# Splitting parts of the first token block and of the first output weights at other places in the order of two engines

## The chip, the cores and the metric

The kernel runs on one core of a Trainium2 chip. The metric is the device time of one execution in microseconds (us), as the median of several executions.

## The reference

Three layers follow one another, all in float32:

- Attention over 4 batches, 8 heads, 576 positions and a head size of 64, each position seeing itself and the 127 before it, with a linear bias by distance.
- A first feed-forward layer over the 2304 tokens:

```python
h = x @ w_in                                   # 512 -> 1024
e = np.exp(h - np.max(h, axis=-1, keepdims=True))
solu = h * e / (np.sum(e, axis=-1, keepdims=True) + 1e-09)
mu, var = np.mean(solu, -1), np.mean((solu - mu) ** 2, -1)
x2 = (solu - mu) / np.sqrt(var + 1e-06) * g_ln @ w_out   # 1024 -> 512
```

- A second, gated one:

```python
g, val = x2 @ w_gate, x2 @ w_val               # 512 -> 1536 each
out = (g / (1 + np.exp(-g)) * val) @ w_out2    # 1536 -> 512
```

## The kernel before

**Number format.** Each float32 operand of a matmul is split into a high part (a rounded copy, made on ScalarE) and a low part (operand minus high part, made on VectorE or GpSimd). A product is then three matmuls: high by high, high by low, low by high (`PASSES`). So `xs_hi`/`xs_lo` are the parts of the activations of the second layer, `w_hi`/`w_lo` of its gate and value weights, `wo_hi`/`wo_lo` of its output weights and `lot_hi`/`lot_lo` of the gated values. A low part is written over its operand.

**Stages.** Attention and the first layer go tile by tile, 18 tiles of 128 tokens (`TILES`), in `step(t, ...)`; step t does the scores of tile t + 1, the attention and hidden product of tile t, and the statistics, `normalise` and transposes of tile t - 1. In the last steps (t = 16, 17, 18) work of the next stage is put among them at places written out by hand with `is_at`.

**Second layer, gates and values.** The tokens are three blocks of 768 (`BLOCKS`), the 1536 gated columns twelve chunks of 128. `ORDER` lists the 36 pairs of chunk and block, n = 0 to 35; `LAST` is 35. Each such period computes a gate chunk and a value chunk by a seven-product scheme of the Strassen kind: of a 2 by 2 partition of activations and weights, four blocks and four sums (or differences) of them are multiplied. The operands of x are called slots, `X_ORDER[0]` is the order in which block 0's seven are split and used: A11, S3, S2, A22, A12, S1, S4. The S slots are sums that GpSimd makes. TensorE's order in `period(n)`, six matmuls each: product 1 (A11), product 7 (S3), product 3 of period n - 1 (`product_3`, S4), then product 6 (S2, "the T2 product"), 4 (A22), 2 (A12) and 5 (S1). Several of these add into a bank that another engine has to copy first:

- `keep_p1(n)`, `keep_p7(n)`, `keep_p16(n)` on ScalarE copy a bank to memory. Product 6 waits for the first, 4 for the second, 5 for the third.
- `gate_b(n)`, `gate_a(n)`, `val_b(n)` on VectorE add a bank to such a copy. `gate_b` waits for product 4 and `keep_p16`, `gate_a` for product 2, `val_b` for product 5. Product 3 waits for `val_b`.
- `sigmoid(n)` on ScalarE waits for both gates, `silu(n)` on VectorE for the sigmoid; then come `st_b(n)` and `st_a(n)`, the product with the value halves. `st_a(n)` waits for product 3.

GpSimd meanwhile forms sums of weights and of stored values (`w_sums_part`, `pair_sums`, `wo_sums_part`).

**Second layer, output.** `out_product(g, p)` is product g (of 7 by 3 blocks) for half p of the rows, with six chunks of three matmuls. A product reads three lots (768 columns each), chunk c lot c // 2. `OPS` is 21. The first of these products shares the banks with the last periods: TensorE does some of its chunks, then `product_3(LAST)`, then the others. It waits for `wo_done`, which `wo_lo_part(0)` raises, and for `lot_done`, once per lot, which counts `lot_lo_part` in order.

**What sets the order.** Every engine runs its list in program order and stops at a wait. On ScalarE a period is `keep_p1`, `keep_p7`, `extra(n, 0)`, `keep_p16`, `extra(n, 1)`, `sigmoid`, `extra(n, 2)`, where `extra` holds the high parts of coming weights and lots. On VectorE it is `st_a(n - 1)`, `gate_b`, `gate_a`, `val_b`, `silu`, `st_b`, with low parts in between in some periods. `wo_hi_part(0)` waits for product 3 of period 33 besides, since it is written where parts of block 1 lay; `wo_hi_part(1)` waits for sums that GpSimd makes. `xs_lo_part` waits for the same slot's high part and, for all but S4, for all of the block's sums. All engines' copies through `copy` have one line in the profile, L798; the matmuls of all gate and value products have L620, those of the output products L780, GpSimd's sums L1480.

Of the kernel before, what the change touches and what calls it, by code (L numbers as in the profile page):

```python
# [33 lines left out]
TILES = TOK // P  # L34
# [18 lines left out]
LAST = len(ORDER) - 1  # L53
# [8 lines left out]
CHUNKS2 = C2 // 2  # L62
# [20 lines left out]
def layers_kernel(nc, first_d, early_d, qk_d, v_d, wa_d, wb_d, wo_d, gain_d, const_d, out_d):  # L83
    x2_d = nc.dram_tensor("x2_scratch", (P, CM, TOK), F32, kind="Internal").ap()
    u_d = nc.dram_tensor("unit_scratch", (BLOCKS, 7, LOTS, P, 2, HALF), F32, kind="Internal").ap()
    with ExitStack() as ctx:
# [214 lines left out]
        def is_at(value, n):  # L301
            return isinstance(value, int) and value == n
# [207 lines left out]
        def _(pe):  # L510
# [272 lines left out]
                if chunks[-1] == CHUNKS2 - 1:  # L783
                    last.then_inc(op_ready(g)[0], 1)

            out_product(0, 0, range(0, 3))
            product_3(LAST)
            out_product(0, 0, range(3, CHUNKS2))
            out_product(0, 1)
            for g in range(1, OPS):  # L790
                for p in range(2):
# [4 lines left out]
        def _(act_e):  # L796
# [122 lines left out]
            def step(t, odd, gx, att, cur, prev, ahead):  # L919
                f = 0 if odd else 2  # L920
                spare = isinstance(t, int) and t >= TILES
                if att:
                    copy_prev(t + 1, 0, 1 - odd)
                if ahead:
                    split_qk(t + 2, 0, odd)
                if cur:
                    x_hi_part(t, odd)
                if att:
                    exp_scores(t + 1, 0)
                if is_at(t, TILES):  # L930
                    for slot in X_ORDER[0][1:5]:
                        xs_hi_part(0, slot)
                if is_at(t, TILES + 1):
                    for slot in X_ORDER[1][:3]:
                        xs_hi_part(1, slot)
                if is_at(t, TILES + 2):
                    for slot in X_ORDER[1][3:5]:
                        xs_hi_part(1, slot)
                copy_x2(gx, f, spare)
                if is_at(t, TILES):  # L940
                    keep_p1(0)
                    xs_hi_part(0, X_ORDER[0][5])
                    keep_p7(0)
                    xs_hi_part(0, X_ORDER[0][6])
                    keep_p16(0)
                    normalise(t - 1, 1 - odd)
                    for lot in (1, 2):
                        w_hi_part(1, lot)
                if is_at(t, TILES + 1):
                    sigmoid(0)  # L950
                if is_at(t, TILES + 2):
                    for slot in X_ORDER[1][5:]:
                        xs_hi_part(1, slot)
                if is_at(t, TILES - 2):
                    for lot in (1, 2):
                        w_hi_part(0, lot)
                if att:
                    copy_prev(t + 1, 1, 1 - odd)
                if prev and not is_at(t, TILES):
                    normalise(t - 1, 1 - odd)  # L960
                if is_at(t, TILES - 1):
                    act_e.wait_ge(x_done, TILES)
                    xs_hi_part(0, X_ORDER[0][0])
                if att:
                    exp_scores(t + 1, 1)
                if ahead:
                    split_qk(t + 2, 1, odd)
                if prev:
                    ln_hi(t - 1, 0, 1 - odd, gx + 1)
                if cur:  # L970
                    exp_hidden(t, odd)
                if prev:
                    ln_hi(t - 1, 1, 1 - odd, gx + 1)
                copy_x2(gx, f + 1, spare)
                if is_at(t, TILES - 3) or is_at(t, TILES - 2):
                    w_hi_part(t - TILES + 3, 0)
# [45 lines left out]
            def extra(n, place):  # L1022
# [9 lines left out]
                for c in range(W_BUFS, C2):  # L1032
                    if n == LAST_OF[c - W_BUFS] + (3 if c > 3 else 2):
                        w_hi_part(c, place)
                if n == LAST - 1 and place:
                    wo_hi_part(place - 1)
                    if place == 2:
                        lot_hi_part(0)
                if n == LAST:
# [55 lines left out]
        def _(dve):  # L1095
# [145 lines left out]
            def step(t, odd, gx, att, cur, prev, ahead):  # L1241
# [2 lines left out]
                    find_max(t + 1, 0)  # L1244
                if cur:
                    x_lo_part(t, odd)
                if is_at(t, TILES):
                    for slot in X_ORDER[0][:3]:
                        xs_lo_part(0, slot)
                if prev:  # L1250
                    find_stats(t - 1, 1 - odd)
                    scale_variance(t - 1, 1 - odd)
                if att:
                    invert_sums(t + 1, 0)
                if is_at(t, TILES):
                    for slot in X_ORDER[0][3:]:
                        xs_lo_part(0, slot)
                if att:
                    select_own(t + 1, 1, 1 - odd)
                    find_max(t + 1, 1)  # L1260
                if cur:
                    max_hidden(t, 0, odd)
                if att:
                    invert_sums(t + 1, 1)
                if cur:
# [2 lines left out]
                    unfold(t + 1, 0)  # L1268
                if prev:
                    ln_lo(t - 1, 0, 1 - odd, gx + 1)  # L1270
                if cur:
                    make_solu(t, odd)
                if att:
# [74 lines left out]
            for n in range(1, LAST + 1):  # L1348
# [3 lines left out]
                    st_a(n - 1)  # L1352
                if n == 4:
                    xs_lo_part(2, X_ORDER[2][0])
                if n == LAST:
                    lot_lo_part(1)
                    lot_lo_part(2)
                gate_b(n)
                gate_a(n)
                if n == 5:  # L1360
# [1 line left out]
                if n == 4:  # L1362
                    xs_lo_part(2, X_ORDER[2][1])
                val_b(n)
                if n == 4:
                    for slot in X_ORDER[2][2:6]:
                        xs_lo_part(2, slot)
# [2 lines left out]
                if n == 4:  # L1370
                    st_a(n)
                if n == LAST - 1:
                    wo_lo_part(0)
                    lot_lo_part(0)
            st_a(LAST)
            wo_lo_part(1)
            for k in range(LOTS, 2 * LOTS):
# [305 lines left out]
```

## Time and profile before

| | |
|---|---|
| time, median of 3 executions | 727.16 us (726.68 to 727.82) |
| the profiled execution, its own time | 726.93 us |
| its span in the trace | 725.1 us |
| TensorE busy, matmuls | 714.0 us (98%), 4752 matmuls |
| TensorE busy, weight loads | 683.7 us (94%) |
| VectorE busy | 480.8 us (66%) |
| ScalarE busy | 414.5 us (57%) |
| GpSimd busy | 385.9 us (53%) |
| granted TensorE clock, mean | 0.999 of 2.4 GHz |

The span is the traced part of one execution, 1.8 us shorter than the time of that execution. Busy matmul time counts overlapping records once; two neighbours overlap, since one starts about 0.17 us behind the other and its record is 0.33 us long. All times in the rows below are microseconds from the start of the span, in the form: start, length, engine, line, operation, output<-inputs, shapes, count of merged instructions, and in brackets how long the engine was idle just before and what ended that. Engines are called PE (TensorE), PEld (its weight loads), DVE (VectorE), ACT (ScalarE), POOL (GpSimd) and SP.

### The profile page before, as it was taken

To read this page: it belongs to the slowest core of one execution; us is meant where nothing else is said; L and a number is where in the kernel's file an instruction comes from. 1 tells how busy PE (TensorE), PEld (TensorE's weight loads), DVE (VectorE), ACT (ScalarE), POOL (GpSimd) and SP (SyncE) were. 2 spreads that over 40 slices of the span, in tenths; PEclk is the share of its full clock that TensorE was granted. 3 is DMA by queue.
4 is the path that set the end of the run, shared out by engine and by line. 5 is a ranking of instruction groups with operands and counts; after the bars stand their busy time and mean duration, and the time that the engine had idled before them with its cause. 6 is when DMAs were issued, how large, how long until landed. Compare 5 with 4: busy or idle time off the path is not lost.

```text
span 725.1 us, 13271 instructions
## 1 busy us (share of the span) xinstructions
PE 714.0 (98%) x4752; PEld 683.7 (94%) x4752; DVE 480.8 (66%) x851; ACT 414.5 (57%) x847; POOL 385.9 (53%) x398
## 2 busy tenths in 40 slices
PE   8899999999999999999999999999999999999998
PEld 6778999999999999999999999999999999999998
DVE  3897777777777776666885656555556599754651
ACT  5898777777777776475534434343433388255340
POOL 2677444455444445874928958859576926400000
PEclk9999999999999999999999999999999999999999
DMA  8723354333333323034224242334336656795822
GB/s 328 241 99 146 124 196 140 123 120 126 116 124 144 123 73 116 15 117 146 77 106 135 95 163 81 133 104 153 105 106 240 233 201 231 246 402 198 265 87 87
DMA packets 49484, 109.92 MB, mean 152 GB/s; under 512 B 4000, under 2 KB 30496, under 8 KB 49440
## 3 DMA queue, kind: packets, MB, share of 16 engines
q1 hardware_dynamic: 49440, 109.33, 43.5%
q8 instruction: 27, 0.44, 0.2%
q14 instruction: 17, 0.14, 0.1%
HBM read 75.11 MB, written 34.21 MB: 151 GB/s over the span
## 4 chain that ended last, share of the span: by engine, by line
PE 92%; DVE 3%; DMA 2%; ACT 1%; issue 1%; SPq 1%; POOL 0%; DVEq 0%
PE banks L620 35%; PE banks L780 18%; PE banks L606 14%; PE banks L579 13%; PE banks L565 4%; PE banks L592 2%; PE banks L542 2%; PE banks L543 2%; PE banks L551 2%; DMA stage<-in_wa 1%; DMA early<-in_first 1%; ACT fold L825 1%; PE banks L529 1%; DVE xs_lo L1184 0%; DVE wo_lo L1200 0%
## 5 line engine op out<-in xcount | busy, mean ns | idle before, releaser
L620 PE MATMUL banks<-xs_hi,w_hi 128*128 128x384 f32 x504 | 168.9, 335 | 1.2 <-DVE v_sum L1222 0.8
L620 PE MATMUL banks<-xs_hi,w_lo 128*128 128x384 f32 x504 | 168.4, 334 | 0.0
L620 PE MATMUL banks<-xs_lo,w_hi 128*128 128x384 f32 x504 | 168.4, 334 | 0.0
L620 PEld LDWEIGHTS banks<-xs_hi,w_hi 128*128 128x128 f32 x504 | 94.6, 188 | 2.5 <-DVE v_sum L1222 1.3
L620 PEld LDWEIGHTS banks<-xs_lo,w_hi 128*128 128x128 f32 x504 | 94.6, 188 | 0.0
L620 PEld LDWEIGHTS banks<-xs_hi,w_lo 128*128 128x128 f32 x504 | 94.6, 188 | 0.0
L606 PE MATMUL banks<-lnt_hi,wout_hi 128*128 (+1 forms) x288 | 85.5, 297 | 0.0
L780 PE MATMUL banks<-lot_hi,wo_lo 128*128 128x384 f32 x252 | 84.2, 334 | 0.0
L780 PE MATMUL banks<-lot_hi,wo_hi 128*128 128x384 f32 x252 | 84.2, 334 | 0.0
L780 PE MATMUL banks<-lot_lo,wo_hi 128*128 128x384 f32 x252 | 84.2, 334 | 0.0
L798 ACT ACTIVATE g_sum<-banks 128x384 f32<-128x384 f32 x84 | 41.1, 491 | 71.0 <-PE banks L620 55.9
L606 PE MATMUL banks<-lnt_lo,wout_hi 128*128 (+1 forms) x288 | 81.4, 283 | 0.0
L606 PE MATMUL banks<-lnt_hi,wout_lo 128*128 (+1 forms) x288 | 81.4, 283 | 0.0
L1207 DVE TENSOR_TENSOR lot_lo<-lot_raw,lot_hi 128x768 fp32r<-128x768 f32 x63 | 61.7, 1035 | 21.9 <-ACT lot_hi L798 21.9
L1425 POOL TENSOR_TENSOR fold<-fold,pinv 128x512 f32<-128x512 f32 x36 | 37.5, 1040 | 58.8 <-DVE pinv L1116 58.8
L1401 POOL TENSOR_TENSOR k_lo<-qk_raw,kq 64x512 fp32r<-64x512 f32 x28 | 35.9, 1284 | 59.1 <-ACT kq L798 59.1
L1480 POOL TENSOR_TENSOR w_raw<-w_raw 128x256 f32<-128x256 f32 x48 | 40.4, 841 | 45.9 <-DMA w_raw<-in_wb 43.0
L1507 POOL TENSOR_TENSOR w_lo<-w_raw,w_hi 128x256 fp32r<-128x256 f32 x77 | 63.6, 860 | 0.6 <-ACT w_hi L798 0.6
L579 PE MATMUL banks<-win_hi,xt_hi 128*128 128x512 f32 x144 | 56.8, 394 | 2.5 <-issue 1.3
L798 ACT ACTIVATE lot_hi<-lot_raw 128x768 fp32r<-128x768 f32 x63 | 48.1, 837 | 17.6 <-DMA lot_raw<-unit_scratch 17.6
L606 PEld LDWEIGHTS banks<-lnt_hi,wout_hi 128*128 128x128 f32 x288 | 55.0, 191 | 2.6 <-issue 2.6
L825 ACT ACTIVATE fold<-fold,scaled 128x128 f32<-128x128 f32 x144 | 56.1, 391 | 1.2
(100 smaller groups left out, 1722.1 us busy)
## 6 DMA issues: line engine op xcount, KB each, us to landing
lot_raw<-unit_scratch SPq DMA_DIRECT2D x63, 384.0 KB, 4.9
qk_raw<-in_qk SPq DMA_DIRECT2D x28, 768.0 KB, 4.3
unit_scratch<-st_sums SPq DMA_DIRECT2D x18, 576.0 KB, 4.3
unit_scratch<-st_even SPq DMA_DIRECT2D x18, 384.0 KB, 2.5
unit_scratch<-st_odd SPq DMA_DIRECT2D x18, 384.0 KB, 3.2
w_raw<-in_wb SPq DMA_DIRECT2D x12, 512.0 KB, 4.6
v<-in_v SPq DMA_DIRECT2D x18, 256.0 KB, 2.6
x_scratch<-x_out SPq DMA_DIRECT2D x18, 256.0 KB, 2.7
```

Source lines behind the costliest of these rows:

```text
L565: last = mm(ps_x[HD * half:HD * (half + 1), c * P:(c + 1) * P], v[:, of_v, head * HD:(head + 1) * HD], of_p[:, g, 2 * pair + half, :], sta ...
L579: last = mm(ps_h[:, n, :], xt[l][:, odd, c, :], win[r][:, c, n * 512:(n + 1) * 512], start=c == 0 and k == 0, stop=c == CM - 1 and k == 2)
L606: last = mm(ps, wout1[l][:, c, f * P:(f + 1) * P], lnt[r][:, gx % 2, c, :], start=c == 0 and n == 0, stop=c == C1 - 1 and n == 2)
L620: last = mm(ps[n % 2], w_of[l][:, k * P:(k + 1) * P], x_of[r][:, k * HALF:(k + 1) * HALF], start=start and k == 0 and i == 0, stop=k == 1 ...
L780: last = mm(ps[p], w_of[l][:, c, p * P:(p + 1) * P], lot_parts[lot % RING][r][:, cols], start=start and c == 0 and i == 0, stop=c == CHUNK ...
L798: return nc.scalar.activation(out, in_, ACT.Copy)
L825: last = nc.scalar.activation(fold[:, g, i, :], fold[:, g, i, :], ACT.Exp, scale=HD ** -0.5, bias=scaled[:, g, i:i + 1], accum_out=psumrow ...
L1207: nc.vector.tensor_tensor(lo[:, :], lot_raw[k % RING][:, :], hi[:, :], ALU.subtract).then_inc(lot_done, 1)
L1401: nc.gpsimd.tensor_tensor(k_lo[k, g, :, odd, :], qk_raw[k, g, :, 2 * odd, :], kq[k, g, :, 3 * odd, :], ALU.subtract).then_inc(k_lo_done, 1)
L1425: nc.gpsimd.tensor_tensor(fold[:, g, :, :], fold[:, g, :, :], inv, ALU.mult).then_inc(probs_ready, 1)
L1480: last = nc.gpsimd.tensor_tensor(out[:, cols], one[:, cols], two[:, cols], op)
L1507: last = nc.gpsimd.tensor_tensor(w_parts[b][1][:, slot, :], w_raw[b][:, slot, :], w_parts[b][0][:, slot - 1, :], ALU.subtract)
```

## The change

No operation is added or removed, and no tile or transfer changes. Operations stand at other places of the order on three engines.

- **Block 0, ScalarE.** In step 17 the high parts of A11, S3, S2 and A22 are made together behind `normalise`, where only A11's was. In step 18 those of A12 and S1 are made first (before: S3, S2, A22, A12, with S1 behind `keep_p1(0)`).
- **Block 0, VectorE.** In step 17 A11's low part is made behind the first row maximum and S3's behind the first `ln_lo`. In step 18 the statistics of tile 17 come first, then the other five low parts (before: A11, S3 and S2 ahead of the statistics, four behind).
- **Output weights.** `wo_hi_part(0)` moves from `extra(34, 1)` to `extra(34, 0)`, ahead of `keep_p16(34)`; `wo_hi_part(1)` stays. `wo_lo_part(0)` moves from the end of VectorE's period 34 to between `st_a(33)` and `gate_b(34)`.
- **Lots.** The low part of lot 1 moves from behind `st_a(34)` to the end of period 34, and that of lot 2 from there to behind `val_b(35)`.
- **TensorE.** It does two chunks of the first output product ahead of `product_3(LAST)`, not three.

```diff
--- before.py
+++ after.py
@@ -783,9 +783,9 @@
                 if chunks[-1] == CHUNKS2 - 1:
                     last.then_inc(op_ready(g)[0], 1)
 
-            out_product(0, 0, range(0, 3))
+            out_product(0, 0, range(0, 2))
             product_3(LAST)
-            out_product(0, 0, range(3, CHUNKS2))
+            out_product(0, 0, range(2, CHUNKS2))
             out_product(0, 1)
             for g in range(1, OPS):
                 for p in range(2):
@@ -928,7 +928,7 @@
                 if att:
                     exp_scores(t + 1, 0)
                 if is_at(t, TILES):
-                    for slot in X_ORDER[0][1:5]:
+                    for slot in X_ORDER[0][4:6]:
                         xs_hi_part(0, slot)
                 if is_at(t, TILES + 1):
                     for slot in X_ORDER[1][:3]:
@@ -939,7 +939,6 @@
                 copy_x2(gx, f, spare)
                 if is_at(t, TILES):
                     keep_p1(0)
-                    xs_hi_part(0, X_ORDER[0][5])
                     keep_p7(0)
                     xs_hi_part(0, X_ORDER[0][6])
                     keep_p16(0)
@@ -960,7 +959,8 @@
                     normalise(t - 1, 1 - odd)
                 if is_at(t, TILES - 1):
                     act_e.wait_ge(x_done, TILES)
-                    xs_hi_part(0, X_ORDER[0][0])
+                    for slot in X_ORDER[0][:4]:
+                        xs_hi_part(0, slot)
                 if att:
                     exp_scores(t + 1, 1)
                 if ahead:
@@ -1032,8 +1032,9 @@
                 for c in range(W_BUFS, C2):
                     if n == LAST_OF[c - W_BUFS] + (3 if c > 3 else 2):
                         w_hi_part(c, place)
-                if n == LAST - 1 and place:
-                    wo_hi_part(place - 1)
+                if n == LAST - 1:
+                    if place != 1:
+                        wo_hi_part(place // 2)
                     if place == 2:
                         lot_hi_part(0)
                 if n == LAST:
@@ -1244,22 +1245,21 @@
                     find_max(t + 1, 0)
                 if cur:
                     x_lo_part(t, odd)
-                if is_at(t, TILES):
-                    for slot in X_ORDER[0][:3]:
-                        xs_lo_part(0, slot)
                 if prev:
                     find_stats(t - 1, 1 - odd)
                     scale_variance(t - 1, 1 - odd)
                 if att:
                     invert_sums(t + 1, 0)
                 if is_at(t, TILES):
-                    for slot in X_ORDER[0][3:]:
+                    for slot in X_ORDER[0][2:]:
                         xs_lo_part(0, slot)
                 if att:
                     select_own(t + 1, 1, 1 - odd)
                     find_max(t + 1, 1)
                 if cur:
                     max_hidden(t, 0, odd)
+                if is_at(t, TILES - 1):
+                    xs_lo_part(0, X_ORDER[0][0])
                 if att:
                     invert_sums(t + 1, 1)
                 if cur:
@@ -1268,6 +1268,8 @@
                     unfold(t + 1, 0)
                 if prev:
                     ln_lo(t - 1, 0, 1 - odd, gx + 1)
+                if is_at(t, TILES - 1):
+                    xs_lo_part(0, X_ORDER[0][1])
                 if cur:
                     make_solu(t, odd)
                 if att:
@@ -1352,9 +1354,8 @@
                     st_a(n - 1)
                 if n == 4:
                     xs_lo_part(2, X_ORDER[2][0])
-                if n == LAST:
-                    lot_lo_part(1)
-                    lot_lo_part(2)
+                if n == LAST - 1:
+                    wo_lo_part(0)
                 gate_b(n)
                 gate_a(n)
                 if n == 5:
@@ -1362,6 +1363,8 @@
                 if n == 4:
                     xs_lo_part(2, X_ORDER[2][1])
                 val_b(n)
+                if n == LAST:
+                    lot_lo_part(2)
                 if n == 4:
                     for slot in X_ORDER[2][2:6]:
                         xs_lo_part(2, slot)
@@ -1370,8 +1373,8 @@
                 if n == 4:
                     st_a(n)
                 if n == LAST - 1:
-                    wo_lo_part(0)
                     lot_lo_part(0)
+                    lot_lo_part(1)
             st_a(LAST)
             wo_lo_part(1)
             for k in range(LOTS, 2 * LOTS):
```

## Rows read from the trace of the kernel before

**Rows 1.** The page, its first line.

```profile
span 725.1 us, 13271 instructions
```

**Rows 2.** The chain that ended last: start us, length us, what.

```profile
333.69 247.99 PE banks L620 x1428
```

**Rows 3.** TensorE's waits: us in total, times, longest us.

```profile
PE banks L620 <- DVE v_sum L1222: 0.8, 1, 0.8
```

**Rows 4.** Timeline, TensorE, 314 to 316: start us, length us, what, [idle before].

```profile
314.31 0.34 PE L620 MATMUL banks<-xs_hi,w_lo 128*128 128x384 f32 x1
315.04 0.41 PE L620 MATMUL banks<-xs_hi,w_hi 128*128 128x384 f32 x1 [0.40 <-DVE xs_lo L1184]
315.29 0.34 PE L620 MATMUL banks<-xs_lo,w_hi 128*128 128x384 f32 x1
```

**Rows 5.** Timeline, ScalarE, 300 to 318 us.

```profile
302.21 0.83 ACT L798 ACTIVATE xs_hi<-x_raw 128x768 fp32r<-128x768 f32 x1
305.38 0.60 ACT L798 ACTIVATE lnt_hi<-banks 128x512 fp32r<-128x512 f32 x1 [2.34 <-PE banks L592]
...
308.96 3.04 ACT L798 ACTIVATE xs_hi<-x_raw 128x768 fp32r<-128x768 f32 x4
...
316.71 1.25 ACT L844 ACTIVATE solu<-solu,shift,factor 128x1024 f32<-128x1024 f32 x1 [1.40 <-POOL shift L1436]
```

**Rows 6.** Timeline, VectorE, 307 to 318 us.

```profile
307.11 1.22 DVE L1144 TENSOR_TENSOR solu<-banks,solu 128x1024 f32<-128x1024 f32 x1 [0.40 <-ACT solu L837]
308.60 0.69 DVE L1170 TENSOR_TENSOR lnt_lo<-banks,lnt_hi 128x512 fp32r<-128x512 f32 x1 [0.27 <-ACT lnt_hi L798]
309.20 2.69 DVE L1184 TENSOR_TENSOR xs_lo<-x_raw,xs_hi 128x768 fp32r<-128x768 f32 x3
311.81 1.28 DVE L1153 BATCH_NORM_STATS2 stats<-solu 128x6 f32<-128x512 f32 x2
...
313.93 3.56 DVE L1184 TENSOR_TENSOR xs_lo<-x_raw,xs_hi 128x768 fp32r<-128x768 f32 x4
```

**Rows 7.** Timeline, TensorE, 584 to 593 us.

```profile
584.63 0.45 PE L620 MATMUL banks<-xs_hi,w_hi 128*128 128x384 f32 x1
...
588.91 0.33 PE L780 MATMUL banks<-lot_hi,wo_hi 128*128 128x384 f32 x1
...
590.29 0.34 PE L780 MATMUL banks<-lot_hi,wo_lo 128*128 128x384 f32 x1
591.43 0.44 PE L620 MATMUL banks<-xs_hi,w_hi 128*128 128x384 f32 x1 [0.80 <-DVE v_sum L1222]
...
592.58 0.33 PE L780 MATMUL banks<-lot_hi,wo_hi 128*128 128x384 f32 x1
```

**Rows 8.** Timeline, ScalarE, 578 to 585 us.

```profile
578.96 1.48 ACT L798 ACTIVATE wo_hi<-wo_raw 128x1536 fp32r<-128x1536 f32 x1
581.25 0.85 ACT L916 ACTIVATE st_even<-g_sum 128x768 f32<-128x768 f32 x1 [0.80 <-DVE g_sum L1217]
...
584.11 0.47 ACT L798 ACTIVATE g_sum<-banks 128x384 f32<-128x384 f32 x1
```

**Rows 9.** Timeline, VectorE, 582 to 591 us.

```profile
582.17 0.95 DVE L1227 TENSOR_TENSOR st_even<-g_sum,st_even 128x768 f32<-128x768 f32 x1
...
584.34 2.57 DVE L1200 TENSOR_TENSOR wo_lo<-wo_raw,wo_hi 128x1536 fp32r<-128x1536 f32 x1
...
590.37 0.54 DVE L1217 TENSOR_TENSOR g_sum<-banks,g_sum 128x384 f32<-128x384 f32 x1
```

**Rows 10.** Timeline, GpSimd, two short stretches at 579 and 582 us.

```profile
578.13 1.98 POOL L1480 TENSOR_TENSOR wo_raw<-wo_raw,wo_raw 128x384 f32<-128x384 f32 x2
...
581.23 2.77 POOL L1480 TENSOR_TENSOR wo_raw<-wo_raw,wo_raw 128x384 f32<-128x384 f32 x2
```

**Rows 11.** Tiles w_lo on VectorE and wo_lo: duration ns min/median/max.

```profile
L1192 DVE TENSOR_TENSOR w_lo<-w_raw,w_hi x1: 2834/2834/2834, 351.3 to 351.3; 128x1792 fp32r<-128x1792 f32 x1
...
L1200 DVE TENSOR_TENSOR wo_lo<-wo_raw,wo_hi x7: 1743/1751/2570, 584.3 to 618.5; 128x1536 fp32r<-128x1536 f32 x7
```

## Prediction

> **What bounds the kernel now.** I first read the page: the profiled execution spans 725.1 us [rows 1]. Then the chain that ended last: nearly all of it is TensorE, and one piece of it, 1428 matmuls of the gate/value products in 247.99 us from 333.69 on, is 173.7 ns a matmul without a hole [rows 2]. So a product of six matmuls is 1.04 us and a period of seven 7.28 us. Only time in which TensorE stands still can be won. The waits of TensorE name what stands in it: in the products the largest is 0.8 us behind a value sum [rows 3], then 0.4 us behind a low part of x [rows 4]; the rest is in attention and opening, which the change doesn't touch. The matmul records overlap, so a hole is worth its start-to-start distance less 0.17, not the idle figure. I looked at three places in the timeline:
>
> - period 0, fourth product: 314.31 to 315.04, where 0.17 is normal, and the next matmul 0.25 behind [rows 4]: 0.56 + 0.08 = 0.64 us.
> - period 35, its T2 product at 584.63: four products take until 588.91, which is 4.28 for 4.16 [rows 7]: 0.12 us.
> - the last product 3, between parts of the first output product: 590.29 to 591.43, and then 1.15 for six matmuls until 592.58 [rows 7]: 0.97 + 0.11 = 1.08 us.
>
> Together 1.84 us: more than this can't come out of it. A measurement of this kernel tells about 0.2%, 1.45 us, from no change.
>
> **Part 1, x parts of block 0: −0.64 us.** Nothing is added; seven high and seven low parts only move. On ScalarE, S3, S2 and A22 follow A11 in step 17. A11 starts at 302.21, and four such copies took 3.04 us at 308.96, so the four end at 305.25; the next ScalarE work, the high part of the transposed statistics tile, starts at 305.38 [rows 5]. They fit into a gap, with 0.13 us over. If they overran, that copy and the exponent behind it would be late.
>
> On VectorE, three low parts stood ahead of the last tile's statistics: from 309.20, with the statistics at 311.81 and the four other low parts from 313.93 in 3.56 us [rows 6]. The third product after A11 waits for the first of those four. Now A11's low part lies ahead of the second row maximum, in idle time, and S3's ahead of the product `solu` (307.11). A low part costs 0.87 us of pace (309.20 to 311.81 for three). S3's starts at about 306.6, behind the first `lnt` low part, so `solu` starts at 307.5 instead of 307.11. GpSimd may be at its weight sums then; the most that it adds to such a split is the 0.8 us of [rows 11], worked out below, and then `solu` starts at 308.3. It takes 1.22 and the last `lnt` low part 0.69 [rows 6], 1.9 in all, so the statistics start at 309.4 to 310.2, not 311.81, and, with the 2.12 us from 311.81 to 313.93 and the 0.95 of a part, S2's low part ends at 312.5 to 313.3. TensorE wants it at 313.44 (two products behind 311.36), A22's at 314.48, 0.9 later than S2's. Both in time, with 0.1 to 0.2 us to spare in the worse case. The evictions of the banks, for which TensorE waits too, have fewer of ScalarE's copies around them than before.
>
> What is late next would be the last normalise, 316.71 [rows 5], needed by the transposes that now come at 317.6. Its statistics are 1.7 to 2.4 us earlier, so it starts at about 315.1, when ScalarE has evicted S2's bank, and ends 1.2 us ahead of need. Nothing moves on SP's or any DMA queue. Hence the whole 0.64 is kept; TensorE then runs to period 34 without a hole [rows 2], so it isn't given back.
>
> **Part 2, output weights and lots.** TensorE's products are the same; three of its matmuls go behind the last product 3. Before, VectorE split `wo_lo` 0 at 584.34 and three lots behind it [rows 9], and so the gates and values of period 35 came late, until TensorE waited at 590.29. After: the first `wo_hi` a place sooner, before `keep_p16(34)`; `wo_lo` 0 ahead of `gate_b(34)`; lots 0 and 1 behind period 34; lot 2 behind `val_b(35)`. TensorE needs just lot 0 in its first two chunks.
>
> But what is queued behind `wo_lo` 0? `gate_b(34)`, `gate_a(34)`, and, through them, the sigmoid of 34; behind that on ScalarE stand `wo_hi` 1, the high part of lot 0, and `keep_p1(35)`. From sigmoid to `keep_p1(35)` ScalarE was busy without a pause: from 581.25 to 584.11, 2.86 us [rows 8]. And this `keep_p1` already just missed TensorE's T2 product, at 584.63 [rows 7]. So each delay of that sigmoid is a stall, one for one.
>
> The sum: ScalarE's `wo_hi` 0 waits for product 3 of period 33, whose results are there at 584.63 − 7.28 + 0.16 + 0.04 = 577.55. It took 1.48 [rows 8], so it ends at 579.03 and `wo_lo` 0 starts at 579.06. Let it take D. Then two gates, each 0.55 long [rows 9] and starting 0.08 before the one ahead ends (as 309.20 does behind 308.60 [rows 6]), and the sigmoid starts at 579.06 − 0.06 + D + 0.47 + 0.55 + 0.04 = 580.06 + D. Against 581.25 it is D − 1.20 late. TensorE's T2 product of 35 starts at 584.63 + D − 1.20. From there 4.28 for four products, 1.04 for two chunks of the output product, 1.04 for product 3, and 0.52 for the third chunk: 6.88 us. Before, the same amount was done at 591.43 + 1.15 = 592.58, which is 7.95 behind 584.63. So part 2 gives 1.07 − (D − 1.20) = **2.27 − D**.
>
> D: alone such a split takes 1.75 (median of seven), with GpSimd busy it took 2.57 [rows 9, 11]. At 579.06 GpSimd is in the middle of its sums of the output weights. Its operations take 1.01 us; in the trace one runs from 578.13, the next starts at 579.10 [rows 10]. The row nearest to this is the `silu` at 582.17: it began 0.03 ahead of a GpSimd sum (581.23 + 0.97 = 582.20), wasn't lengthened (0.95), and the sum was, to 1.8 [rows 9, 10]. Here it's 0.04 ahead. So VectorE most likely goes first, D = 1.75 to 1.8, I take **1.78**: part 2 = 0.49 us. If it is a hair late, it waits out one sum: 1.75 + 1.0 = 2.75, and part 2 = −0.48. With the row's 2.57 it is −0.30.
>
> The largest split of the trace beside GpSimd, 1792 columns, took 2.83 [rows 11], where 1.75 × 1792 / 1536 = 2.04 is what it needs alone: 0.79 more, less than one sum and not double. The Trainium skill ("SBUF — State Buffer", section "Who interferes with whom") calls the port pair of VectorE and GpSimd an exclusive lock and not a split of bandwidth. The trace agrees (0.79 us). If both shared it half and half, D would be 3.5 and part 2 −1.23; with the lock it's 1.78 or 2.75.
>
> The rest of part 2 at D = 1.78, step by step with the same durations: GpSimd has five sums left at 579.10, they end near 587.4 and lengthen `st_b(34)` and both lots by 0.7 to 0.8 each, as the splits beside it were [rows 9, 11]; lot 1 ends at 588.1, `st_a(34)` at 588.5 (TensorE wants it at 589.5), `val_b(35)` at 590.24, product 3 wants it at 590.53. 0.3 us are left, so product 3 no longer waits. Lot 2 ends at 591.1, wanted at 592.6; `wo_lo` 1 and lot 3 at 595.5, wanted at 596.8.
>
> **Sum.** 0.64 + 0.49 = 1.13 us off the profiled execution's own 726.93: 725.80. The median shown, 727.16, is 0.23 above it: **726.0** against that.
>
> **Rivals.**
> - *The split loses its turn* (D 2.57 to 2.75). For it: 0.04 us is a thin lead, and part 1 may shift things by as much. Against: the `silu` row. Sum 0.64 − 0.30 to −0.48 = 0.16 to 0.34 gain: 726.9. The stall then sits before T2 of period 35 (1.4 to 1.6 us) and the one before product 3 is gone. Chance 0.27.
> - *Part 1 gives less*: S2's low part is held up twice (0.7 more) and ends at 313.9, TensorE waits 0.5 us: sum 0.6, 726.5. Against it: between the sums and the next weights GpSimd has only three tiny operations. Chance 0.10.
> - *Slower*: `wo_lo` 0 has to let two or more sums go ahead, or shares with them. It decides from D = 2.91 on (0.64 + 2.27), for a measurable loss D must be 4.4, three sums. At D = 3.75 it is +0.84: 728.0. For it: at 579.06 GpSimd has five sums in a row to do [rows 10]. Against it: none of the two splits that ran beside it is lengthened by more than 0.82 [rows 9, 11]. Chance 0.06.
> - *More than forecast*: the three holes close almost entirely, 1.5 to 1.84: 725.4. D can't be under 1.75 by any row, so ScalarE's chain would have to be quicker than read. Chance 0.12.
> - The forecast, a gain of 0.8 to 1.45: 0.45.
>
> **Range.** From 725.3 (nearly all holes closed) to 727.3 (the lost turn, and the 0.4 us by which runs differ). Faster by over 0.2% needs 1.45 us of the 1.84: 0.15. Within: 0.82. Slower, by the three sums: 0.03.
>
> **What would show it.** Part 1: no hole in period 0, its products 1.04 apart, the first transposes behind it at 317.6. Part 2: duration and start of the 128×1536 split near 579; sigmoid of 34 at 581.2 (581.8 less 0.64); TensorE's wait for ScalarE's `g_sum` before T2 of 35 grown to about 0.7, and none before the last product 3. Wrong if the T2 stall is missing or over 1.6 us, or if a new hole opens in periods 1 to 5 or behind the first output product.

## The result, and the profile after

The changed kernel takes 725.26 us (median of 15, 723.87 to 726.38), the kernel before on the same chips 726.53 us (median of 15, 725.35 to 727.82). The ratio is 0.9983, with a 95% interval of 0.9975 to 0.9991: 1.2 us faster, somewhere between 0.7 and 1.8. The forecast was 726.0 us against a base of 727.16, a ratio of 0.9984. The ratio is met, though to 0.0001 partly by luck, since its interval is 0.0016 wide. What happened between the engines is what the likeliest case said. The number of microseconds missed the range's lower end of 725.3 by 0.04, because the base had been taken from three executions and later stood 0.63 lower.

The profiled execution of the changed kernel took 725.18 us, its span is 723.4 us. First the chain that ended last, in two stretches of it (start, length, what). The 36 matmuls of period 0 now run as one piece and the eight transposes follow at once.

```profile
310.79 6.25 PE banks L620 x36
317.04 0.87 PE banks L592 x8
317.91 14.39 PE banks L606 x120
332.30 3.82 PE banks L620 x22
```

The next stretch has an interruption at 362.63 that the forecast did not have, a low part of x of block 2.

```profile
332.30 28.10 PE banks L620 x162
...
360.89 1.70 DVE xs_lo L1185
...
362.63 213.68 PE banks L620 x1230
```

At the change of stage the chain goes over ScalarE's copy of product 1 to the T2 product of period 35 (583.97), and then stays on TensorE through the two chunks of the output product, product 3 and the rest.

```profile
583.55 0.38 ACT g_sum L798
...
583.97 4.44 PE banks L620 x24
588.41 1.04 PE banks L780 x6
589.45 1.04 PE banks L620 x6
590.49 14.56 PE banks L780 x84
```

TensorE's waits within the products (us in total, times, longest): the value sum of [rows 3] is gone, and ScalarE's copy stands in its place.

```profile
PE banks L620 <- ACT g_sum L798: 0.4, 1, 0.4
...
PE banks L620 <- DVE xs_lo L1185: 0.2, 1, 0.2
```

ScalarE's timeline at block 0 answers to [rows 5]. The four high parts end at 304.52, just ahead of the copy at 304.65, and the last `normalise` starts 2.30 us sooner than at 316.71 (1.58 of it beside the 0.72 us by which all of this lies earlier, see below).

```profile
301.49 3.03 ACT L798 ACTIVATE xs_hi<-x_raw 128x768 fp32r<-128x768 f32 x4
304.65 0.60 ACT L798 ACTIVATE lnt_hi<-banks 128x512 fp32r<-128x512 f32 x1
...
314.41 1.24 ACT L844 ACTIVATE solu<-solu,shift,factor 128x1024 f32<-128x1024 f32 x1
```

VectorE's, for [rows 6]: S3's low part is held up (1.50 instead of 0.95), `solu` starts at 307.32, the statistics at 309.05, and S2's low part at 311.16.

```profile
305.89 1.50 DVE L1185 TENSOR_TENSOR xs_lo<-x_raw,xs_hi 128x768 fp32r<-128x768 f32 x1
307.32 1.21 DVE L1145 TENSOR_TENSOR solu<-banks,solu 128x1024 f32<-128x1024 f32 x1
...
309.05 1.27 DVE L1154 BATCH_NORM_STATS2 stats<-solu 128x6 f32<-128x512 f32 x2
...
311.16 0.96 DVE L1185 TENSOR_TENSOR xs_lo<-x_raw,xs_hi 128x768 fp32r<-128x768 f32 x1
```

The start of product 1 of period 0 was at 311.35 before and is at 310.63 here. These 0.72 us arise ahead of all that the change touches (the high part of A11, which stands where it did just ahead of the moved ones, already starts at 301.49 for 302.21): that start was anywhere from 310.29 to 311.46 in the twelve traces, with the same code ahead of step 17. So a fair measure inside one trace is the distance from that start to the start of the very last matmul: 410.54 us before (311.35 to 721.89), 409.53 us after (310.63 to 720.16). That is 1.01 us less, by the work that the change concerns.

### The profile page after: what moved, and what is told of

Same layout as the page of the kernel before. It is cut to its first block, busy times and chain, and to the rows that moved or that the text cites. A ratio compares the mean times of both kernels' runs of the same rounds, so it can differ in the third digit from the quotient of the medians.

```text
span 723.4 us, 13271 instructions
## 1 busy us (share of the span) xinstructions
PE 714.7 (99%) x4752; PEld 684.6 (95%) x4752; DVE 483.1 (67%) x851; ACT 415.0 (57%) x847; POOL 390.0 (54%) x398
## 4 chain that ended last, share of the span: by engine, by line
PE 95%; DVE 2%; issue 1%; DMA 1%; ACT 1%; POOL 0%; SPq 0%; POOLq 0%; DVEq 0%
PE banks L620 35%; PE banks L780 18%; PE banks L606 15%; PE banks L579 14%; PE banks L565 4%; PE banks L592 2%; PE banks L551 2%; PE banks L542 2%; PE banks L543 2%; PE banks L529 1%; DMA early<-in_first 1%; ACT wo_hi L798 0%; DVE xs_lo L1185 0%; ACT fold L825 0%; DVE p_own L1125 0%
## 5 line engine op out<-in xcount | busy, mean ns | idle before, releaser
L1510 POOL TENSOR_TENSOR w_lo<-w_raw,w_hi 128x256 fp32r<-128x256 f32 x77 | 65.1, 880 | 0.5 <-ACT w_hi L798 0.5
```

Of the source, the lines that this page charges most:

```text
L1510: last = nc.gpsimd.tensor_tensor(w_parts[b][1][:, slot, :], w_raw[b][:, slot, :], w_parts[b][0][:, slot - 1, :], ALU.subtract)
```

## Experiments

All times below are medians; the stretch is the distance just defined, in one trace per row. The row "changed" is the result above. The others ran on three chips, each beside the kernel before, whose median there was 726.39, 726.29 or 726.34 us; their ratios are to that. A hole is the distance from one matmul's start to the next one's, less 0.17. The matmul behind it comes late as well, by 0.08 to 0.11 us, here called the restart: a sum of two numbers is hole and restart, a single number has it in it.

| kernel | time us | ratio to before (95%) | stretch us |
|---|---|---|---|
| before | - | 1 | 410.54 |
| changed | 725.26 | 0.9983 (0.9975 to 0.9991) | 409.53 |
| changed, again | 725.39 | 0.9986 (0.9977 to 0.9995) | 409.35 |
| part 1 alone | 725.75 | 0.9991 (0.9982 to 1.0) | 409.92 |
| part 2 alone | 725.97 | 0.9993 (0.9985 to 1.0002) | 409.99 |
| late turn | 726.42 | 0.9997 (0.9988 to 1.0006) | 410.41 |
| gates first | 725.19 | 0.9988 (0.9979 to 0.9997) | 409.33 |
| and lot 1 late | 725.18 | 0.9982 (0.9973 to 0.9991) | 409.30 |
| and lot 0 high late | 725.28 | 0.9983 (0.9974 to 0.9992) | 409.15 |
| three chunks | 725.04 | 0.9986 (0.9977 to 0.9995) | 409.49 |
| lot 2 on GpSimd | 724.59 | 0.9976 (0.9966 to 0.9986) | 408.96 |
| and S3 first | 724.83 | 0.9981 (0.9972 to 0.999) | 408.89 |

The intervals are 0.0016 to 0.0020 wide, 1.2 to 1.5 us, so they rank the kernels only roughly; the single holes in the traces carry the verdicts. The stretch of the changed kernel differs by 0.18 us between its two traces, and 0.17 of that is one hole, in period 5 (0.44 and 0.27 with its restart). Less this hole the two stretches are 409.09 and 409.07 us. Taken so, part 1 alone is 0.68 us shorter than the kernel before, part 2 alone 0.56, the changed kernel 1.17 and 1.19, and the late turn 0.23.

### Part 1 alone

Only the edits of block 0 in `step`, on ScalarE and VectorE:

```diff
-                    for slot in X_ORDER[0][1:5]:
+                    for slot in X_ORDER[0][4:6]:
...
-                    xs_hi_part(0, X_ORDER[0][0])
+                    for slot in X_ORDER[0][:4]:
+                        xs_hi_part(0, slot)
...
-                    for slot in X_ORDER[0][:3]:
-                        xs_lo_part(0, slot)
...
+                if is_at(t, TILES - 1):
+                    xs_lo_part(0, X_ORDER[0][0])
```

> Only block 0's parts are moved; weights and lots stand as before. My theory: the hole of 0.64 us before the fourth product of period 0 is gone (start to start 0.17), the seven products of period 0 and the transposes follow without a hole, and the T2 product of period 35 and the last product 3 wait as before (0.12 and 1.08 us). Time: 0.4 to 0.7 us under before, ratio 0.9990 to 0.9995. Rival, that the gain is eaten by a new hole in front of block 2's S3 product in period 5: there 0.4 us stand where before it was 0.27, and the net is 0.5. Rival, that part 1 gives nothing: ratio 1.000 and the low parts of S2 or A22 end after TensorE wants them.

The chain of this kernel through period 0, for 36 matmuls and the transposes:

```profile
310.81 6.25 PE banks L620 x36
317.05 0.87 PE banks L592 x8
```

The hole is gone; the holes before the T2 product (0.11) and the last product 3 (1.07) are the old ones. The stretch is 0.62 us shorter. The hole of period 5 is 0.33 us against 0.27, 0.06 more, where the rival had 0.13. Without that hole part 1 gives 0.68 for the 0.64 us forecast. The time alone (0.9982 to 1.0) doesn't separate it from nothing.

### Part 2 alone

Only the edits of output weights, lots and chunks:

```diff
-                if n == LAST - 1 and place:
-                    wo_hi_part(place - 1)
+                if n == LAST - 1:
+                    if place != 1:
+                        wo_hi_part(place // 2)
...
-                if n == LAST:
-                    lot_lo_part(1)
-                    lot_lo_part(2)
+                if n == LAST - 1:
+                    wo_lo_part(0)
                 gate_b(n)
```

> Only the output weights and lots are moved; block 0 stands as before. My theory (2.27 - D): the first low part of the output weights takes D = 1.75 to 1.8, the T2 product of period 35 waits 0.5 to 0.6 us longer than before, the wait before the last product 3 (1.08 us) is gone: 0.5 us under before, ratio 0.9993. With the turn lost, D = 2.6 to 2.75 and the ratio is 1.0004 to 1.0007. Rival, that the two parts only gain together: ratio 1.000 at D = 1.78. The hole of period 0 stays at 0.64 us.

The low part of the weights takes 1.76 us, the hole before T2 of period 35 is 0.66, where before it was 0.12 (both with restart), the one before product 3 is gone, and that of period 0 stays (0.63). The stretch is 0.55 us shorter: 2.27 − 1.76 = 0.51 was the sum. Both parts' gains add, 0.62 + 0.55 = 1.17 against 1.01 and 1.19 of the changed kernel's two traces. The time alone (0.9985 to 1.0002) doesn't separate part 2 from nothing either.

### The late turn

```diff
                 if n == LAST - 1:
+                    dve.wait_ge(wo_hi_done, 1)
+                    nc.vector.memset(gate[:, :], 0.0)
+                    nc.vector.memset(hmax[:, :, :], 0.0)
+                    nc.vector.memset(moments[:, :, :], 0.0)
                     wo_lo_part(0)
```

> The changed kernel, with three memsets of 1 to 4 columns ahead of the first low part of the output weights, so that it starts some 0.1 to 0.2 us later, after GpSimd's next sum has begun. My theory of whole operations taking turns: the low part lasts 2.5 to 2.75 us and not 1.76, the wait before the T2 product of period 35 grows by 0.9 to 1.1 us, the time is 0.9 to 1.1 us over the changed kernel. Rival, that both engines share and the late start costs only itself: 0.1 to 0.2 us over the changed kernel, the low part at 1.8 to 2.0 us.

VectorE's timeline: three memsets, and 0.07 us behind the start of the first of them the low part, now 2.62 us long. The delay expected was 0.1 to 0.2 us; 0.07 was enough.

```profile
578.16 0.06 DVE L1359 MEMSET gate<- 1x1 f32 x1 [0.99 <-ACT wo_hi L798]
578.18 0.06 DVE L1360 MEMSET hmax<- 128x4 f32 x1
578.19 0.06 DVE L1361 MEMSET moments<- 128x4 f32 x1
578.23 2.62 DVE L1201 TENSOR_TENSOR wo_lo<-wo_raw,wo_hi 128x1536 fp32r<-128x1536 f32 x1
```

GpSimd's timeline there. Two sums, 0.98 us apart: the second began at 577.24 + 1.99 − 1.01 = 578.22, which is 0.01 ahead of the low part's 578.23.

```profile
577.24 1.99 POOL L1487 TENSOR_TENSOR wo_raw<-wo_raw,wo_raw 128x384 f32<-128x384 f32 x2
```

And TensorE before the T2 product of period 35: 1.66 start to start, where the changed kernel has 0.72.

```profile
583.53 0.34 PE L620 MATMUL banks<-xs_hi,w_lo 128*128 128x384 f32 x1
585.19 0.44 PE L620 MATMUL banks<-xs_hi,w_hi 128*128 128x384 f32 x1 [1.32 <-ACT g_sum L798]
```

So 0.07 us of delay and 0.86 us of length cost 0.94 us at TensorE, and the stretch is 0.88 longer than the changed kernel's (1.06 than its second trace; 0.94 and 0.96 without the hole of period 5). The changed kernel's own timeline is the other side of it, VectorE first and then GpSimd. The low part starts at 577.86. Of the two sums in GpSimd's row the second begins 0.97 us behind the first, as in [rows 10], at 577.89, 0.03 later. The low part is not lengthened (1.76), and that sum lasts until 580.49, 2.6 us.

```profile
577.86 1.76 DVE L1201 TENSOR_TENSOR wo_lo<-wo_raw,wo_hi 128x1536 fp32r<-128x1536 f32 x1 [0.97 <-ACT wo_hi L798]
...
588.46 0.55 DVE L1223 TENSOR_TENSOR v_sum<-banks,v_sum 128x384 f32<-128x384 f32 x1
```

```profile
576.92 3.57 POOL L1483 TENSOR_TENSOR wo_raw<-wo_raw,wo_raw 128x384 f32<-128x384 f32 x2
```

The rival of shared time (1.8 to 2.0 us) is out. With the turn won or lost at 0.03 and 0.01 us, whole operations follow one another, and the one that starts first goes first. The win at 0.03 wasn't a single lucky draw: in all four traces of kernels with this order (the changed kernel twice, part 2 alone, three chunks) the low part leads by 0.03 to 0.07 us and takes 1.76. But 0.07 us of delay is enough to lose it.

### Gates first

```diff
-                if n == LAST - 1:
-                    wo_lo_part(0)
                 gate_b(n)
                 gate_a(n)
+                if n == LAST - 1:
+                    wo_lo_part(0)
```

> The changed kernel, with the first low part of the output weights behind both gates of period 34 and not ahead of them. My theory: the sigmoid of 34 is 0.5 to 0.6 us earlier, the first product of period 35 is copied as early as before the change, the T2 product waits 0.1 us and no longer 0.65, and nothing new waits at the last product 3, since the value sum of 34 comes at 0.5 us ahead of its need: 0.5 us under the changed kernel, 1.6 to 1.8 under before, ratio to before 0.9975 to 0.9978. Rival, that the T2 wait is ScalarE's own work (weights 1 and lot 0) and not the gates: the wait stays at 0.65 us and the time is that of the changed kernel.

The T2 hole goes down to 0.10, as expected, so the gates and not ScalarE's own work made it 0.66. But the 0.5 us were not gained: the stretch is only 0.02 to 0.20 shorter, which can't be told from nothing, and the ratio 0.9988 is not the expected 0.9975 to 0.9978. TensorE's timeline shows two new holes, before the first output product (0.17 with its restart) and before the last product 3 (0.35):

```profile
587.02 0.34 PE L620 MATMUL banks<-xs_hi,w_lo 128*128 128x384 f32 x1
587.24 0.44 PE L780 MATMUL banks<-lot_hi,wo_hi 128*128 128x384 f32 x1
...
588.23 0.34 PE L780 MATMUL banks<-lot_hi,wo_lo 128*128 128x384 f32 x1
588.64 0.45 PE L620 MATMUL banks<-xs_hi,w_hi 128*128 128x384 f32 x1
```

VectorE is the reason. It makes the low part without delay, but ends the value sum of 35 only at 588.58, and TensorE goes on at 588.64.

```profile
579.40 1.77 DVE L1201 TENSOR_TENSOR wo_lo<-wo_raw,wo_hi 128x1536 fp32r<-128x1536 f32 x1
...
588.04 0.54 DVE L1223 TENSOR_TENSOR v_sum<-banks,v_sum 128x384 f32<-128x384 f32 x1
```

I had checked only the value sum of 34. What waits next was VectorE's list behind it, and with the T2 stall it had been hidden.

### Lot 1 late, and lot 0's high part late

```diff
                 if n == LAST:
+                    lot_lo_part(1)
                     lot_lo_part(2)
...
                     lot_lo_part(0)
-                    lot_lo_part(1)
             st_a(LAST)
```

> The kernel with both gates of 34 ahead of the weights' low part, and besides the low part of lot 1 behind the value sum of 35 instead of ahead of it. In the run before, VectorE came 0.8 us late to that value sum and TensorE stood 0.17 us before the first output product and 0.35 us before the last product 3. My theory: VectorE's list between periods 34 and 35 was what ended last there, so both go to zero, lot 1 (needed one us later) is still in time: 0.5 us under the run before, extra time of TensorE's products in all 0.4 us. Rival: the lots are late now, and the hole moves behind the last product 3, with 0.3 to 0.5 us.

Both holes went, and the rival's came: 0.42 us before the second half of the first output product, which waits for `st_a(35)`. The net is 0.03 us. The second kernel also moves `lot_hi_part(0)` to `extra(35, 0)`:

```diff
-                    if place == 2:
-                        lot_hi_part(0)
                 if n == LAST:
-                    for k in ((1,), (2,), (3, 4, 5))[place]:
+                    for k in ((0, 1), (2,), (3, 4, 5))[place]:
```

> As the one with lot 1 late, and ScalarE makes lot 0's high part behind its copies of products 1 and 7 of period 35. My theory: the copy of product 1 comes 0.7 us sooner, the last 0.11 us before the T2 product go, and no hole is left between period 6 and the end; time 0.1 us under the other, 1.6 to 1.8 us under before (ratio 0.9975 to 0.9978). Rival: lot 0's low part is late and the first output product waits 0.2 us or more.

The T2 hole is entirely gone, but the other stays (0.42), so neither the expected freedom from holes nor the ratio of 0.9975 to 0.9978 came; it is 0.9983. Its TensorE timeline:

```profile
591.97 0.34 PE L780 MATMUL banks<-lot_hi,wo_lo 128*128 128x384 f32 x1
592.46 0.44 PE L780 MATMUL banks<-lot_hi,wo_hi 128*128 128x384 f32 x1
```

In this stretch no wait on ScalarE is left. VectorE runs from 582.00 to `st_a(35)`'s end at 592.40 with pauses of 0.11 us in all, and each of the two further orders tried for its list (gates first, lot 1 late) only moved the hole.

### Three chunks

```diff
-            out_product(0, 0, range(0, 2))
+            out_product(0, 0, range(0, 3))
             product_3(LAST)
-            out_product(0, 0, range(2, CHUNKS2))
+            out_product(0, 0, range(3, CHUNKS2))
```

> The changed kernel with three chunks of the first output product ahead of the last product 3, as before the change. My theory: lot 1's low part ends 1.7 us ahead of that third chunk, the value sum 0.3 us ahead of product 3, so TensorE does the same work in another order without a hole: the changed kernel's time, ratio to before 0.9983, the same holes. Rival, that two chunks carry the gain: a hole of 0.2 us or more before the third chunk or the last product 3.

The holes are those of the changed kernel (0.55 + 0.11 before T2, none behind it), the stretch 409.49 against 409.53. TensorE's edit is worth nothing here.

### Lot 2 on GpSimd, and S3 first

On top of the kernel with lot 0's high part late, GpSimd makes lot 2's low part between its weight sums and `pair_sums(33)`, with a semaphore of its own.

```diff
                 if n == LAST - 2:
+                    pool.wait_ge(lot_hi_done, 3)
+                    hi, lo = lot_parts[2]
+                    for at in range(0, LOT, HALF):
+                        last = nc.gpsimd.tensor_tensor(lo[:, at:at + HALF], lot_raw[2][:, at:at + HALF],
+                                                       hi[:, at:at + HALF], ALU.subtract)
+                    last.then_inc(lot2_done, 1)
                     pool.wait_ge(*op_ready(1))
```

> The kernel with lot 0's high part late, and the low part of lot 2 on GpSimd, which has nothing to do between its sums of the output weights and the stored values. In the run before, VectorE's last value product of 35 ended 0.3 us after TensorE wanted it for the second half of the first output product (hole of 0.42 us). My theory: that hole was VectorE's sum of work, one low part of 0.87 us less closes it; no hole is left behind period 5, TensorE's products have 0.3 to 0.45 us of extra time in all, of 1.20 in the changed kernel: 0.8 us under the changed kernel. Rival: GpSimd's two operations of 1 us each hold up lot 0's and lot 1's low parts by 0.8 us each, and the hole stays or comes in another place.

The chain at the change of stage is TensorE alone, 559.88 to 610 without a break:

```profile
559.88 27.94 PE banks L620 x161
587.82 1.04 PE banks L783 x6
588.86 1.04 PE banks L620 x6
589.90 20.11 PE banks L783 x116
```

GpSimd needed 2.26 us for the two halves, in time that it had idle:

```profile
586.04 2.26 POOL L1587 TENSOR_TENSOR lot_lo<-lot_raw,lot_hi 128x384 fp32r<-128x384 f32 x2 [0.41 <-ACT lot_hi L801]
```

The stretch is 408.96, the shortest but one; the time, 724.59, is the lowest of all, 0.9976 of before, and 0.80 us under the changed kernel on the same chip, as expected. The extra time of its products is 0.65 us, more than the 0.3 to 0.45 expected: 0.52 of it is the hole of period 5, here at its largest, the rest two slow starts at 369 and 371 us (0.04 and 0.10). Less the hole of period 5 the stretch is 0.65 and 0.63 us shorter than the changed kernel's two. The last edit moves block 2's S3 part:

```diff
                 if n == 4:
                     xs_lo_part(2, X_ORDER[2][0])
+                    xs_lo_part(2, X_ORDER[2][1])
                 gate_b(n)
                 gate_a(n)
...
-                if n == 4:
-                    xs_lo_part(2, X_ORDER[2][1])
```

> As the one with lot 2 on GpSimd, and in period 4 block 2's S3 low part stands ahead of both gate sums and not behind them. My theory: the hole before product 7 of period 5 (0.26 to 0.44 us in all runs, the changed kernel's among them) is gone, since that low part, needed at the start of period 5, ends a microsecond sooner; the gates of 4, their sigmoid and the copy of product 1 of period 5 come 1.5 us later and are just in time: 0.3 us under the other, 1.1 under the changed kernel. Rival: that copy is late and TensorE stands 0.1 to 0.5 us before the T2 product of period 5, nothing gained.

The hole before product 7 went, and two others came, 0.05 + 0.08 us before the T2 product of period 5 and 0.29 + 0.08 us at the start of period 6 (369.01). The stretch is 0.07 shorter, the time 0.24 longer, neither of which can be told from none. It is the rival's outcome, in two places.

### The changed kernel again

> The changed kernel itself, beside the two, for a comparison on one chip. By both theories the ratio to before is 0.998 to 0.9985 and the holes are those seen: about 0.4 us before product 7 of period 5, 0.65 us before the T2 product of period 35. What moves from run to run is the start of the first gate product, by up to a microsecond, set in the opening.

Ratio 0.9986, holes of 0.27 us in period 5, where about 0.4 was expected, and 0.66 before T2, stretch 409.35. The other trace had 0.44 us in period 5: that hole varies by at least 0.17 us from run to run of one kernel.

## Why the prediction was right, and where it was wrong

**Part 1, 0.64 us: right.** From product 1 of period 0 to the transposes it is 6.25 us where it was 6.91, 0.67 less. The low part of S3 was held up by GpSimd, by 0.55 us, between the two values given (0 and 0.8). The four high parts ended 0.13 us ahead of the copy behind them, as said.

**"TensorE then runs to period 34 without a hole": wrong.** I took the 1428 matmuls of [rows 2] at 173.7 ns for a chain without holes; a chain piece hides those under a few tenths of a microsecond. The kernel before had one already in its period 5. Its TensorE timeline:

```profile
363.52 0.34 PE L620 MATMUL banks<-xs_hi,w_lo 128*128 128x384 f32 x1
363.85 0.45 PE L620 MATMUL banks<-xs_hi,w_hi 128*128 128x384 f32 x1
```

That is 0.16, and 0.11 for the restart. In the changed kernel it is 0.33 and 0.11:

```profile
362.13 0.34 PE L620 MATMUL banks<-xs_hi,w_lo 128*128 128x384 f32 x1
362.63 0.44 PE L620 MATMUL banks<-xs_hi,w_hi 128*128 128x384 f32 x1 [0.17 <-DVE xs_lo L1185]
```

The missed 0.17 is a term that the sum of the gain put at nothing. (The prediction's sign of error, a new hole in periods 1 to 5, doesn't settle it: the hole was there before and only grew.) The product waits for a low part, made on VectorE right behind `gate_a(4)`, and that is 1.69 us long beside a GpSimd sum where before it took 1.51. The two timelines, before and then after:

```profile
362.29 1.51 DVE L1184 TENSOR_TENSOR xs_lo<-x_raw,xs_hi 128x768 fp32r<-128x768 f32 x1
...
361.97 1.01 POOL L1520 TENSOR_TENSOR st_sums<-st_sums,st_even 128x384 f32<-128x384 f32 x1
```

```profile
360.89 1.69 DVE L1185 TENSOR_TENSOR xs_lo<-x_raw,xs_hi 128x768 fp32r<-128x768 f32 x1
...
360.75 1.02 POOL L1523 TENSOR_TENSOR st_sums<-st_sums,st_even 128x384 f32<-128x384 f32 x1
```

In all eleven traces with the old place of that low part, it ends 0.81 to 0.82 us behind the end of this sum, and the product starts 0.05 to 0.06 us later. So the sum's place sets the hole: it came 1.22 us sooner than before, while TensorE's period 5 began 1.39 sooner, and the hole grew by the difference. GpSimd's work there begins with a landing DMA, at 338.39 before and 337.20 after, 1.19 sooner. Why it keeps step with TensorE to only some tenths wasn't tried. The hole was 0.26 to 0.52 us in the nine traces with part 1 and the old place of that low part, and 0.27 and 0.28 in the two without part 1; since the changed kernel itself gave 0.44 and 0.27, whether part 1 makes it longer on average stays open. S3 first shows that it belongs to the place of that low part.

**D = 1.78: right, at 1.76,** and for the reason given: the low part started 0.03 us ahead of GpSimd's next sum. The rule on the port pair of VectorE and GpSimd (the Trainium skill, "SBUF — State Buffer", section "Who interferes with whom") holds in both traces, 1.76 with the turn won and 2.62 with it lost; for a split of bandwidth the prediction's estimate was 3.5.

**The ScalarE chain, one for one: right.** The timeline of ScalarE after, for [rows 8]: the sigmoid at 580.59 and `keep_p1(35)` 2.86 us behind it.

```profile
576.34 1.49 ACT L798 ACTIVATE wo_hi<-wo_raw 128x1536 fp32r<-128x1536 f32 x1 [0.55 <-PE banks L620]
...
580.59 0.85 ACT L916 ACTIVATE st_even<-g_sum 128x768 f32<-128x768 f32 x1 [2.38 <-DVE g_sum L1218]
...
583.45 0.47 ACT L798 ACTIVATE g_sum<-banks 128x384 f32<-128x384 f32 x1
```

TensorE before the T2 product, with the restart the hole is 0.66, for the 0.12 + 0.58 that the sum had (its terms give D − 1.19, where it says D − 1.20):

```profile
583.25 0.34 PE L620 MATMUL banks<-xs_hi,w_lo 128*128 128x384 f32 x1
583.97 0.44 PE L620 MATMUL banks<-xs_hi,w_hi 128*128 128x384 f32 x1 [0.39 <-ACT g_sum L798]
```

The late turn gives a second point of the line: the low part ends 0.93 later (0.07 of start and 0.86 of length), and the hole is larger by 0.94.

**The last product 3: right.** The value sum of 35 ends at 589.01, and product 3 starts at 589.29 without waiting, 0.28 us of margin for the 0.29 forecast.

**Sum.** 0.67 − 0.17 + 0.53 = 1.03, against 1.01 in the trace pair and 1.13 forecast. Part 2's 0.53 is what was won behind the T2 product less what was lost before it: from that product's start to the end of the third chunk it is 6.88 us (583.97 to 590.85) where it was 7.95, 1.07 less; and period 35 began 1.20 us earlier than before (580.30 for 581.50), its T2 product came only 0.66 earlier, 0.54 lost.

**The number and the range: wrong.** This, and not the hole of period 5, put the time outside the range. The step that failed is "the median shown, 727.16, is 0.23 above it: 726.0 against that", with the range from 725.3. That lower end is 727.16 less all 1.84 us of holes: it let the gain vary, but not the base, and the 0.4 us by which runs differ was added at the upper end only. Over 15 executions, the three of the base among them, the kernel before had a median of 726.53; over the later 25 to 35 of each chip it was 726.29 to 726.39. So the base was 0.63 us too high, half of the whole gain. With 726.53 the same sum gives 725.4, for the 725.26 measured. The spread of one execution comes from the opening at least in part: the first gate product starts up to 1.2 us earlier or later in kernels with the same code ahead of it. What in the opening moves it stays open.

## What to carry to other kernels

Work moved ahead of another item delays all that hangs on that item on other engines: follow it through their queues to the next wait of the bound engine, and do so again for the queue behind it. With TensorE's stalls down to tenths of a microsecond, the sum of VectorE's work in the stretch was the limit here: two reorderings moved the hole from the T2 product to the last product 3 and on to the next output product, and giving one part to an idle engine closed it. No run shows that no other order would have closed it. For changes of 0.1 to 0.2%, compare distances between two events inside one trace, look inside it for a single wait that varies from run to run, and give the base of an absolute forecast its own error, at both ends of the range.

## What the runs showed of the hardware

A start 0.07 us later made an operation 0.86 us longer (1.76 to 2.62). In the pairs read here, in which VectorE and GpSimd both read and write SBUF, the one that started first, by as little as 0.01 (GpSimd, late turn) and 0.03 us (VectorE, changed kernel), ran at its own length, 1.01 and 1.76 us. GpSimd's sum of 1.01 us lasted 2.6 us in the trace when it came 0.03 us second. A VectorE low part of 0.95 us that began while a GpSimd sum of 1.01 us ran ended 0.81 to 0.82 us behind that sum, in eleven traces. A TensorE stall at these products cost 0.08 to 0.11 us more than the wait itself, since the second matmul started 0.25 to 0.29 us behind the first and not 0.17.
